# Layer normalisation of the first MLP: from a VectorE operation to a ScalarE operation with scale and shift

## The edit

The normalisation leaves VectorE's steps and enters ScalarE's. In place of (x + neg_mean) * rstd, ScalarE first makes shift = neg_mean * rstd for each row, and then rstd * x + shift in one activation. It stands in ScalarE's step n right behind the variance, ahead of whatever ScalarE has next: the preparation of the second weights in step 1, the cast of the first y group in step 23, the copies out of PSUM in all steps.

```diff
+            def normalise(n, b):
+                at_least(act, rstd_ready, n)
+                nc.scalar.mul(shift[:, :], neg_mean[:, :], rstd[:, :]).then_inc(shift_ready, 1)
+                at_least(act, shift_ready, n)
+                nc.scalar.activation(solus[(b - 1) % 2], solus[(b - 1) % 2], ACT.Identity, bias=shift[:, :],
+                                     scale=rstd[:, :]).then_inc(ln_ready, 1)
...
                                          bias=1e-6).then_inc(var_ready, 1)
                 if live(n, 0) and state_ends(n):
                     x_hi_part(n)
+                if live(n, 1):
+                    normalise(n, b)
                 if isinstance(n, int) and n == 1:
                     w_mid_hi_half(0)
                     w_mid_hi_half(1)
...
-            def normalise(m, b):
-                at_least(dve, rstd_ready, m - 1)
-                nc.vector.tensor_scalar(solus[b % 2], solus[b % 2], neg_mean[:, :], rstd[:, :],
-                                        ALU.add, ALU.mult).then_inc(ln_ready, 1)
...
-                normalise(2, 2)
                 sum_factors(2, 0)
...
-                normalise(m, b)
                 sum_factors(m, m % 2)
...
-                if live(m, 2):
-                    normalise(m, b)
                 if live(m, 1) and ends:
                     x_lo_part(m)
```

More of the change, by code:

```diff
@@ L157, in attention_and_mlps @@
         rstd_ready = sem("rstd_ready")
+        shift_ready = sem("shift_ready")
         ln_ready = sem("ln_ready")
@@ L222, in attention_and_mlps @@
             g_ln_sb = tensor(ph, "g_ln_sb", [P, KF1])
-            stats = tensor(ph, "stats", [P, 10])
+            stats = tensor(ph, "stats", [P, 11])
             (minus_half, neg_max, exp_sum, guarded, inv_sum, solu_sum, neg_mean, sq_sum, var_eps,
-             rstd) = (stats[:, i:i + 1] for i in range(10))
+             rstd, shift) = (stats[:, i:i + 1] for i in range(11))
             def psum(stack, name, shape):
```

## What the kernel has to compute

```python
def _moe_ref(x, w_in, w_out, g_ln):
    h = x @ w_in                                   # 3072 x 1024
    e = np.exp(h - np.max(h, axis=-1, keepdims=True))
    solu = h * (e / (np.sum(e, axis=-1, keepdims=True) + 1e-09))
    mu = np.mean(solu, axis=-1, keepdims=True)
    var = np.mean((solu - mu) ** 2, axis=-1, keepdims=True)
    ln = (solu - mu) / np.sqrt(var + 1e-06) * g_ln
    return (ln @ w_out).astype(np.float32)
```

## The kernel as it stood

| what | value |
|---|---|
| median of 3 runs | 834.18 us (833.98 to 835.51) |
| profiled execution | 832.55 us, span 830.8 us |
| TensorE busy | 811.3 us (98%) |
| VectorE busy | 406.1 us (49%) |
| ScalarE busy | 247.4 us (30%) |
| GpSimd busy | 185.6 us (22%) |
| normalisation, L682, VectorE, 24 times | 0.812 / 1.308 / 1.492 us (shortest, median, longest) |
| its idle time before, waiting for the power of GpSimd (L488) | 14.7 us in 24 waits |

### Profiler output for the unedited kernel

The page is one execution under the profiler, slowest core; times in us unless marked ns, Lnnn a source line. Parts: engine busy times, 40 slices in busy tenths (PEclk is TensorE's granted clock), DMA queues, the critical chain, the costliest instruction groups (busy, mean ns, idle before and its releaser), DMA issues.

```text
span 830.8 us, 12711 instructions
## 1 busy us (share of the span) xinstructions
PE 811.3 (98%) x4976; PEld 729.0 (88%) x4976; DVE 406.1 (49%) x627; ACT 247.4 (30%) x465; POOL 185.6 (22%) x208
## 2 busy tenths in 40 slices
PE   7989999999999999999999999999999999999998
PEld 6778998998989998889888888888888888888887
DVE  7887788778778777642332322212222322312212
ACT  2633333343333423253222222212222222212212
POOL 6563553545436447420000000000000000000000
PEclk9989999999999999999999999999999999999999
DMA  9632252242432434230110101101010101001001
GB/s 255 197 101 93 85 156 86 90 155 77 123 122 83 156 122 143 65 130 23 38 39 1 39 1 38 39 1 39 0 38 0 38 0 38 0 0 39 1 1 39
DMA packets 27169, 55.81 MB, mean 67 GB/s; under 512 B 2560, under 2 KB 16000, under 8 KB 27136
## 3 DMA queue, kind: packets, MB, share of 16 engines
q1 hardware_dynamic: 27136, 55.35, 21.1%
HBM read 45.90 MB, written 9.44 MB: 67 GB/s over the span
## 4 chain that ended last, share of the span: by engine, by line
PE 72%; issue 11%; POOL 8%; DMA 5%; DVE 2%; ACT 1%; SPq 1%; POOLq 0%; ACTq 0%
PE out_ps L918 6%; PE out_ps L916 6%; PE gate_ps L917 6%; PE gate_ps L918 6%; PE out_ps L917 6%; PE gate_ps L916 6%; PE val_ps L916 6%; PE val_ps L918 6%; PE val_ps L917 6%; DMA rk_sb<-in_rk 3%; PE y_ps L1001 2%; PE h_ps L916 2%; PE h_ps L918 2%; PE h_ps L917 2%; PE lnt_ps L923 2%
## 5 line engine op out<-in xcount | busy, mean ns | idle before, releaser
L874 DVE TENSOR_TENSOR prod<-gate,val_ps 128x512 f32<-128x512 f32 x71 | 48.8, 688 | 258.4 <-ACT gate L613 258.4
L613 ACT ACTIVATE gate<-gate_ps 128x512 f32<-128x512 f32 x71 | 42.4, 597 | 277.9 <-PE val_ps L918 277.9
L918 PE MATMUL out_ps<-wo_hi,prod_lo 128*128 128x384 f32 x288 | 97.1, 337 | 0.0
L916 PE MATMUL out_ps<-wo_hi,prod_hi 128*128 128x384 f32 x288 | 97.0, 337 | 0.0
L917 PE MATMUL out_ps<-wo_lo,prod_hi 128*128 128x384 f32 x288 | 96.7, 336 | 0.0
L918 PE MATMUL gate_ps<-y_hi,gv_lo 128*128 128x512 f32 (+1 forms) x219 | 86.0, 393 | 0.0
L917 PE MATMUL gate_ps<-y_lo,gv_hi 128*128 128x512 f32 (+1 forms) x219 | 85.8, 392 | 0.0
L916 PE MATMUL val_ps<-y_hi,gv_hi 128*128 128x512 f32 (+1 forms) x219 | 84.7, 387 | 0.0
L916 PE MATMUL gate_ps<-y_hi,gv_hi 128*128 128x512 f32 (+1 forms) x219 | 84.6, 386 | 0.0
L918 PE MATMUL val_ps<-y_hi,gv_lo 128*128 128x512 f32 (+1 forms) x219 | 84.6, 386 | 0.0
L917 PE MATMUL val_ps<-y_lo,gv_hi 128*128 128x512 f32 (+1 forms) x219 | 84.6, 386 | 0.0
(11 more groups left out here) (109 smaller groups left out, 1681.9 us busy)
## 6 DMA issues: line engine op xcount, KB each, us to landing
vrk_sb<-in_vrk SPq DMA_DIRECT2D x24, 576.0 KB, 6.0
rk_sb<-in_rk SPq DMA_DIRECT2D x24, 448.0 KB, 4.1
wq_sb<-in_w SPq DMA_DIRECT2D x24, 227.5 KB, 2.9
y_scratch<-yt_sb SPq DMA_DIRECT2D x36, 128.0 KB, 3.3
y_raw<-y_scratch SPq DMA_DIRECT2D x6, 768.0 KB, 4.4
gv_raw<-in_w_gate_val SPq DMA_DIRECT2D x20, 192.0 KB, 5.8
out<-out_sb SPq DMA_DIRECT2D x5, 768.0 KB, 3.6
wo_raw<-in_w_out SPq DMA_DIRECT2D x1, 2304.0 KB, 9.1
```

The costliest lines, as they stand in the source:

```text
L613: nc.scalar.activation(gate[:, i, :], gate_ps[i][:, :], ACT.Sigmoid).then_inc(gate_ready, 1)
L874: nc.vector.tensor_tensor(prod[:, i, :], gate[:, i, :], val_ps[i][:, :], ALU.mult).then_inc(prod_ready, 1)
L916: nc.tensor.matmul(out_ap, hi, w_hi, start=first, stop=False)
L918: return nc.tensor.matmul(out_ap, lo, w_hi, start=False, stop=last)
```

## Measured

Change in run time: +0.79%.

The changed kernel took 840.91 us (median of 5 executions, 839.21 to 844.17) against 834.18 us before: a ratio of 1.0079, 95% interval 1.005 to 1.0108, so it is 0.8% slower. Measured a second time it took 841.59 us against 832.75 us, 1.0104 (1.0088 to 1.0119).

What follows compares the result with a forecast made beforehand. The prediction took TensorE to bound the attention stage, so the move matters only where TensorE waits. It summed 0.5 (ten waits) + 0 (start) + 1.3 (end) to 1.8 us lost, 836.0 us, range 833.6 to 838.4 us.

Steps and rivals of the forecast that it cites:

- 0 to 0.1 us in each of ten waits, about 0.5 us: TensorE's waits for normalised rows: two ScalarE operations take 1.3 to 1.4 us for VectorE's 1.31, about 0.5 us lost.
- The same allowance for the waits at the end of the stage: Late waits for normalised rows, counted among the ten: each also 0 to 0.1 us later, within the 0.5 us.
- The y_hi cast and the copies slip at the end, 1.3 us lost: Stage end: normalising delays the y_hi cast, PSUM copies slip about 1.4 us, transposes already wait for them; 1.3 us lost.
- The start nets to about zero: Stage start: second weights and transposed-keys copy about 2.1 us later, mostly given back by VectorE before the mask; about zero net.
- The way to a faster time, by sparing the half clock after TensorE's wait for the mask: Start: an earlier mask may spare the half clock after TensorE's 2.8 us wait, possibly 832 us; chance of faster 0.12.

## Looking back

### Why the prediction was wrong: right places, one term far too small, one missing

The forecast was 1.8 us slower, 836.0 us in a range up to 838.4; measured were 840.91 us and, a second time, 841.59 us, against 834.18 and 832.75 us before, so 6.7 and 8.8 us slower. The direction was right; the forecast loss was about a quarter of the measured one.

The main cause: the path from GpSimd's power (`rstd`, the reciprocal deviation) to TensorE's transposes of the normalised rows became longer, and TensorE waits at the end of that path in ten of the 24 steps. VectorE needed one operation of 1.31 us in the tiles of the eight middle waits and of 0.97 us in those of the two at the end; ScalarE needs two in series, 0.33 us from the start of the small multiplication (`shift`) to that of the activation and then 1.24 us. Each wait grew by 0.26 us in the middle and 0.6 us in steps 21 and 23, where it reached 1.86 us and TensorE's clock then fell to half. With the small multiplication alone left out, the kernel took 836.34 us and the clock did not fall at those two steps. With ScalarE normalising the 16 middle tiles only it took 836.41 us, and with the last five tiles back on VectorE 838.2 us, both against 834.32 us before.

Step by step:

- **"0 to 0.1 us in each of ten waits, about 0.5 us."** The mechanism was right, the size wrong. The forecast sized the two operations by neighbours on ScalarE of 0.20 and 1.12 us (the variance and the squares); they take 0.29 and 1.24 us. Eight middle waits went from 0.34 to 0.60 us, which makes the 2.0 us that the trace shows between steps 4 and 20. The neighbours were poorly chosen: the 0.20 us one takes its scale and bias as numbers in the instruction, the 1.12 us one takes only its bias from a tile. The Trainium skill, "ScalarE: Activation LUTs", section "What ACT_TABLE_LOAD costs", gives 186 ns + 0.833 ns per element and about 93 ns for each operand read from a `[128,1]` tile; an estimate from that is 0.28 us and 1.23 us, and the trace agrees (0.294 and 1.242 us).
- **The same allowance for the waits at the end of the stage.** This is the step that failed most. Three things were missed. VectorE's operation was priced at its median, 1.31 us, but took 0.97 us in the tiles of those two waits, so the path grew by 0.6 us and not 0.1. The waits were 1.26 us already. And in the traces of the changed kernel 1.86 us was followed by half clock, which the sum left out for these waits; 1.26 us (before) and 1.53 us (without the multiplication) were not. Steps 21 and 23 came out 2.0 to 2.1 us longer each, 4.2 us that the sum had at 0.2 at most; 1.5 to 1.6 us of each is the clock, since in the one such step without a fall (first tile on VectorE, cast behind the copies) the step was 0.53 us longer.
- **"The y_hi cast and the copies slip at the end, 1.3 us lost."** The cast prepares the first group of the gated MLP, and the copies out of PSUM behind it hold back the transposes of step 24. Right in mechanism and nearly in size: step 24 was 1.54 us longer in one trace and 3.11 us in another, in which the clock fell there too. With the cast put behind the copies, step 24 was 0.14 us longer, so it was ScalarE's order.
- **"The start nets to about zero."** The forecast was a loss of 2.1 us where ScalarE first normalises, given back one step later by VectorE. Nearly right: step 2 lost 2.2 us, and it was given back less completely, so that 0.4 to 0.7 us were lost in two traces of the changed kernel; a kernel with the same start (the last five tiles on VectorE) lost 3.0 us, with a half clock from about 56 us for some 10 us. With the first tile left on VectorE the start was 1.84 us shorter than before: the give-back was real, and ScalarE's first normalisation used it up.
- **The way to a faster time, by sparing the half clock after TensorE's wait for the mask.** That wait did shrink, from 2.8 to 1.6 us, but the clock still fell behind it (from 50 to 60 us 0.77 and 0.83 in the two traces, 0.66 before), and it fell in new places: from 40 to 50 us it was 0.83, where TensorE now waits 2.7 us for the transposed keys, and at the end of the stage.

In the second trace the loss of 9.8 us divides into 2.0 us in the middle, 4.2 us in steps 21 and 23, 3.1 us in step 24 and 0.4 us in the start. These are not prices that add in every execution: whether the clock falls behind a wait of 1.85 to 2.07 us varied, and what decides it stays open.

### What to carry to other kernels

An operation that is moved to a less busy engine stays on the same chain of dependent work; what counts is its length there, counted with every small operation that the new form adds in series, and priced for the tiles in which somebody waits, not by the median over all. In a program-ordered engine, look also at what stands behind the new instruction, above all in the first and last steps, where one-off work is queued. Where TensorE already waits long, price a longer wait with and without a fall of its clock: here waits that grew from 1.26 to 1.86 us made their steps 2.0 to 2.1 us longer with a fall and 0.53 us without one.

### What the runs showed of the hardware that was not expected

- The VectorE operation of 128x1024 took 0.81 or 0.82 us in the four tiles beside which GpSimd did nothing (one at 373.20 us), 0.97 us in four beside most of a 0.50 us cast of GpSimd and the begin of a 1.33 us subtraction (one at 317.74), 1.31 us in fifteen beside a 0.83 us multiplication of GpSimd (one at 181.87), and 1.49 us in the one that GpSimd's 2.42 us of work covered (at 45.54); ScalarE's took 1.24 us in all 24 tiles. That GpSimd's work is what stretches it is read from these times and was not tested. The Trainium skill, "GPSIMD Engine Reference", in its table of specifications, lists the SBUF interfaces of GpSimd as shared with VectorE, with contention where a VectorE instruction is in a 2-port perf mode or has two SBUF inputs. The longer times beside GpSimd's work agree with that; in which mode this instruction ran, no run here shows.
- At the end of the stage, behind waits of TensorE of 1.85 to 2.07 us, the clock fell to 1.2 GHz seven times in nine, and never behind waits of 1.26 to 1.75 us there; of two steps of one execution with nearly the same wait (1.86 and 1.85 us) one was 2.11 us longer and the other 0.53 us. In the same execution, with the first tile on VectorE, a wait of 1.59 us for the mask at the start was followed by a fall (from 50 to 60 us the clock was 0.83), so the length of the wait alone does not decide. What does was not found.
